# Output groups 4 to 7 and the second half of x1 one step later, output copies ahead of query features, query transposes ahead of the tail's projection

## The chip, the cores and the metric

The kernel runs on one core of a Trainium2 chip. The metric is the device time of one execution in microseconds (us); three executions of the kernel before gave 849.75, 851.21 and 847.88 us, median 849.75.

The core has a matrix engine (TensorE, in the profile PE for its matmuls and PEld for its weight loads), VectorE (DVE), ScalarE (ACT), GpSimd (POOL) and SyncE (SP, which here only issues DMAs). Each engine runs its own instructions in program order; between engines there are only semaphores. So an instruction that waits holds up all that stands behind it on its engine.

## The reference

Three layers in a row, on a batch of 4, with 576 tokens, 8 heads of 64 and a model width of 512:

```python
def phi(x):                                # feature map, for q and for k
    proj = einsum('bhsd,df->bhsf', x, w_phi)            # 64 -> 128
    proj = proj - max(abs(proj), axis=-1)
    return concat([exp(proj), exp(-proj)])              # 256 features
kv = einsum('bhsf,bhsd->bhfd', phi(k), v);  z = sum(phi(k), axis=2)
attn = (phi(q) @ kv) / (phi(q) @ z + 1e-6)

h = relu(x @ w_in)                         # 512 -> 1024
conv_out = 3-tap convolution of h along the tokens, per channel
x = (h * sigmoid(conv_out)) @ w_out        # 1024 -> 512

u = x + (x.T @ U @ V).T                    # mixes tokens, rank 32
out = u + relu(u @ w_ch1) @ w_ch2          # 512 -> 2048 -> 512
```

## The kernel before

**Numbers.** Every fp32 product is made of three passes of a rounded format (fp32r): a value is split into `hi`, its rounding, and `lo`, the rest, and `three` (lines 1075 to 1078) adds hi times hi, hi times lo and lo times hi in PSUM. So nearly every result that TensorE has to read again is first copied from PSUM to a `hi` tile by ScalarE and then subtracted into a `lo` tile by VectorE; only then may TensorE go on with it.

**Stages.** The first stage (up to 71 us) is attention alone. Then attention runs interleaved with the gated layer and the token mixing of the batches before it (71 to 385 us), the last batch's gated layer follows, and from about 450 us on only the last layer is left.

**Ticks.** The first stages are written by hand as ticks. In every tick each engine's program has a fixed list of calls, and each call belongs to a group g (a pair of heads, 16 in all, 5 ticks apart). In group g's ticks TensorE projects two key parts (`K0`, `K1`), a tail of 64 query and 64 key rows (`TL`), and two query parts (`Q0`, `Q1`). `tp_use` says which transpose is made in a tick: a group's queries (`"q"`, tile `qr` to PSUM tile `tpb`) in the tick `TL`, its tail (`"t"`) one tick before that. A result of a tick is copied by ScalarE (`transposed_high`, `xq_hi`) and VectorE (`transposed_low`, `xq_lo`) in the next tick. For the tail VectorE also makes `nm` (maxima, L828) and `dt` (the difference, L843).

**Batch steps.** Each of the batches b = 0, 1, 2 has 20 ticks of its own for the gated layer and the mixing, numbered m = 0 to 19, from tick 26, 46 and 66 on. In every tick TensorE calls `mlp(b, m, piece)` with pieces 0, 1 and 2: pieces 0 and 1 ahead of the tick's projection, piece 2 behind its projection and transposes. What a piece does is set by tables and by `out_parts`:

- m = 0 to 7: hidden units, 24 matmuls a half.
- `out_parts`: the eight output groups e = 0 to 7 (four column blocks, two token halves each), 24 matmuls of 288 columns each (`mb<-g_hi,woutr`). Groups 4 to 7 all use one PSUM bank, so each waits (`s_ox`) until ScalarE has copied the one before out to `x1` (`out_evac`, in the profile `ACTIVATE x<-mb`).
- `X1_AT`: x1 is transposed back, in two halves of the channels g = 0 and 1, each in three parts i = 0, 1, 2 (`mb<-ident,x`, L1229), all three into the same bank: part 1 waits for `s_xml`, VectorE's `xt_lo` of part 0, and part 2 for that of part 1. Half 1 needs all eight output groups to have been copied.
- `TU_AT`: x1 times U (`mb<-xt_hi,u_st`, ten matmuls), then ScalarE's and VectorE's `mix`.
- `HU_AT`: four products with V per half (`mb<-v_hi,mix`), each added to x1 by VectorE (`add_hu`, L917).

The last of these three batches (b = 2) has its own rules: half 1 is not mixed in these ticks, and groups 6 and 7 stand in halves at m = 14 to 17.

**ScalarE at m = 10.** The tick finishes output groups 0 and 1. On ScalarE `query_features` (the exponentials `qf`) stands ahead of `mlp(b, m, 0)`, which copies the two groups out; on TensorE output group 2 waits in piece 2 of that tick for the first of these copies.

Of the kernel before, what the change touches and what calls it, by code (L numbers as in the profile page):

```python
# [5 lines left out]
def program(nc: bass.Bass, q, k, v, w_phi, w_in, conv_w, w_out, U, V, w_ch1, w_ch2, out):  # L6
# [4 lines left out]
    B, H, S, D = q.shape  # L11
# [4 lines left out]
    J1 = FF1 // P  # L16
# [38 lines left out]
    K0, K1, TL, Q0, Q1 = range(PERIOD)  # L55
# [40 lines left out]
    def tp_use(tick):  # L96
        for kind, offset in (("o", T_OUT), ("q", T_Q), ("k", T_K), ("t", T_TAIL)):
            if here(tick, offset) is not None:
                return kind, here(tick, offset)
        return None  # L100
# [7 lines left out]
    def unit_at(tick):  # L108

        g, u = divmod(tick, PERIOD)  # L110
        return (g, u) if 0 <= g < NP else (None, None)
# [8 lines left out]
    def out_parts(b, m, piece):  # L120

        if b == B - 2 and 14 <= m < 18:
            e, part = 6 + (m - 14) // 2, m % 2
            return [(e, part * J1 // 2, (part + 1) * J1 // 2)] if piece == 0 else []
        if 12 <= m < 16:
            return [(m - 8, 0, J1)] if piece == 0 else []
        if m == 8 or m == 9:
            part = (0, J1 // 2) if m == 8 else (J1 // 2, J1 - 1)
            return [(piece, *part)] if piece < 2 else []
        if m == 10:  # L130
            return [[(0, J1 - 1, J1), (1, J1 - 1, J1)], [], [(2, 0, J1)]][piece]
        if m == 11 and piece < 2:
            return [(m - 8, 0, J1 // 2)] if piece == 0 else [(m - 8, J1 // 2, J1)]
        return []
# [4 lines left out]
    GC = C // 2  # L139
    XP = 3  # L140
    X1_AT = {(12, 0): (0, 0), (12, 1): (0, 1), (13, 1): (0, 2),
             (15, 2): (1, 0), (16, 1): (1, 1), (17, 0): (1, 2)}
    TU_AT = {(14, 0): 0, (17, 2): 1}
    HU_AT = {(14, 2): (0, (0,)), (15, 0): (0, (1,)), (15, 2): (0, (2,)), (16, 1): (0, (3,)),
             (18, 1): (1, (0,)), (18, 2): (1, (1,)), (19, 2): (1, (2, 3))}

    HU_LAST = {(15, 0): (0, (0, 1, 2)), (16, 0): (0, (3,))}

# [19 lines left out]
    with ctx:  # L168
# [118 lines left out]
        s_phi_ld, s_const_ld, s_const_rdy = sem("phi_ld"), sem("const_ld"), sem("const_rdy")  # L287
# [302 lines left out]
        def _(act):  # L590
# [36 lines left out]
            def key_features(g, u):  # L627
                act.wait_ge(s_dif, PERIOD * g + u + 1)
                act.wait_ge(s_con, max(0, 3 * (g - 1) + u + 1))
                if u == TL:  # L630
                    exp2([feat_t[KROWS, :, s, :] for s in range(2)], dt[KROWS, :, :], s_exk)
                else:
                    exp2([feat[:, u, :, s, :] for s in range(2)], dk[:, u, :, :], s_exk)
# [43 lines left out]
            def mlp(b, m, piece):  # L677
                if 0 < m < J1 and piece < 2:
                    relu(b, m, piece, M[:, piece, :])
                if m == 0 and piece == 1:  # L680
                    for half in range(2):
                        relu(b, 0, half, M[:, half, :])
                if (m, piece) in X1_AT:
                    g, i = X1_AT[m, piece]
                    if beside(b, g):
                        x1_high(b, g, i, M[:, mix_bank(g), :])
                for e, _, last in out_parts(b, m, piece):
                    if last == J1:
                        out_evac(b, e, M[:, out_bank(e), :])
                if (m, piece) in TU_AT:  # L690
                    g = TU_AT[m, piece]
                    if beside(b, g):
                        mix_high(b, g, M[:, mix_bank(g), :])
# [16 lines left out]
            for tick in TICKS:  # L710
                b, m = mlp_at(tick)
                use = tp_use(tick - 1)
                if use is not None:
                    transposed_high(*use)
                g, u = unit_at(tick - 1)
                if b is None and g is not None and u == K0:
                    key_features(g, u)
                for half in range(2):
                    g = here(tick, FM0 + half)
                    if g is not None:  # L720
                        query_features(g, half)
                if tick == MLP0:
                    act.wait_ge(s_const_ld, 16 * 7)
                if (b, m) == (0, J1):
                    act.wait_ge(s_const_rdy, 2)
                mlp(b, m, 0)
                g, u = unit_at(tick - 1)
                if (b is not None or u != K0) and g is not None and u <= TL:
                    key_features(g, u)
                mlp(b, m, 1)  # L730
                g = here(tick, 4)
                if g is not None:
                    key_values(g)
                if 0 <= m < J1:
                    first_tap(b, m)
                if 1 <= m <= J1:
                    tanh(b, m - 1)
                mlp(b, m, 2)


            b = B - 1
# [69 lines left out]
        def _(dve):  # L811
# [107 lines left out]
            def mixing(b, m, piece):  # L919
                if (m, piece) in X1_AT:  # L920
                    g, i = X1_AT[m, piece]
                    if beside(b, g):
                        x1_low(b, g, i, M[:, mix_bank(g), :])
                if (m, piece) in TU_AT:
                    g = TU_AT[m, piece]
                    if beside(b, g):
# [145 lines left out]
        def _(pe):  # L1072
# [16 lines left out]
            def transposes(kind, g):  # L1089
                n = TPN[kind, g]  # L1090
                if n:
                    pe.wait_ge(s_xl, n)
                if kind in "kq":
                    raw, ld = (kr, s_kld) if kind == "k" else (qr, s_qld)
                    pe.wait_ge(ld[g % 2], 32 * (g // 2 + 1))
                    for t in range(TM):
                        last = nc.tensor.transpose(TP[:, t * P:(t + 1) * P], raw[:, g % 2, t, :, :].rearrange("p h d -> p (h d)"), ident[:, :])
                if kind == "t":
                    pe.wait_ge(s_tld[g % 2], 32 * (g // 2 + 1))
                    last = nc.tensor.transpose(TP[:, 0:P], tl[:, g % 2, :, :].rearrange("p h d -> p (h d)"), ident[:, :])  # L1100
                if kind == "o":
                    pe.wait_ge(s_num, g + 1)
                    pe.wait_ge(s_kvd, min(g + 2, NP))
                    for t in range(TM):
                        last = nc.tensor.transpose(TP[:, t * P:(t + 1) * P], at[:, g % 2, token_slot(t), :], ident[:, :])
                    last = nc.tensor.transpose(OTAIL, at[:, g % 2, token_slot(TM), :], ident[:, :])
                last.then_inc(s_tp, 1)
# [142 lines left out]
            def mlp(b, m, piece):  # L1250
# [16 lines left out]
                for e, first, last in out_parts(b, m, piece):  # L1267
# [4 lines left out]
                    outputs(b, e, first, last, M[:, out_bank(e), :])  # L1272
                if (m, piece) in TU_AT:
                    g = TU_AT[m, piece]
# [17 lines left out]
            for tick in TICKS:  # L1292
                b, m = mlp_at(tick)
                if tick == T_K + 1:
                    for n in (2 * NF, NF):
                        mm(QN[:, 0, 0:n], feat_t[:, 0, 0, :], feat_t[:, 0, :, :].rearrange("p s f -> p (s f)")[:, 0:n],
                           start=True, stop=True)
                new = here(tick, K0 + 2)
                if b is None and new is not None:
                    contract_k(new, K0)  # L1300
                for half in range(2):
                    g = here(tick, FM0 + half)
                    if g is not None:
                        query_by_feature(g, half)

                g = here(tick, CQ0)
                if b is None and g is not None:
                    contract_q(g, 0)
                g = here(tick, CQ0 + 1)
                if g is not None:  # L1310
                    for half in range(0 if mlp_at(tick - 1)[0] is not None else 1, 2):
                        contract_q(g, half)
                g = here(tick, K0 + 3)
                if g is not None and mlp_at(tick - 1)[0] is not None:
                    contract_k(g, K0)
                g = here(tick, TL + 2)
                if g is not None:
                    contract_k(g, K1)
                    contract_k(g, TL)
                mlp(b, m, 0)  # L1320
                mlp(b, m, 1)
                g, u = unit_at(tick)
                if g is not None:
                    if tick == 0:
                        pe.wait_ge(s_phi, 2)
                    project(g, u)
                use = tp_use(tick)
                if use is not None:
                    transposes(*use)
                mlp(b, m, 2)  # L1330


            b = B - 1
# [146 lines left out]
```

## Time and profile before

| | |
|---|---|
| Median of three executions | 849.75 us (847.88 to 851.21) |
| The profiled execution's own time | 846.62 us |
| Its span, from the first to the last instruction | 844.8 us |
| PE busy | 825.8 us (98%) |
| DVE, ACT, POOL busy | 382.4, 294.4, 104.8 us |
| Attention alone | 0 to 71.4 us |
| Batch steps of b = 0 and b = 1, attention beside them | 71.4 to 175.4 and 175.4 to 280 us |
| Batch steps of b = 2 | 280 to 385 us |

A row of the timeline gives the start, the duration, the engine, the line and the operation; matmuls overlap, so the time that one takes is read from start to start. A bracket behind a row is the idle time of that engine before it, and what ended it. Output group matmuls have L1076, L1077 and L1078, as every threefold product has.

### The profile page before, as it was taken

Reading aid. Unit: us, or ns where it says so; the run is one execution under the profiler, and the core shown is the slowest. Engines: PE = TensorE matmul, PEld = TensorE weight load, DVE = VectorE, ACT = ScalarE, POOL = GpSimd, SP = SyncE. Lnnn points to the kernel's source line nnn. Section 1 sums busy time; section 2 is a strip of 40 time slices with the busy share of each in tenths; the row PEclk is TensorE's granted clock in tenths of the full one; section 3 lists DMA queues with packets and bytes.
Section 4 is the critical chain, followed back from the end, with each engine's and each line's share of the span. In section 5 each row is a group of like instructions: output and inputs, shape, how many; then the busy total and the mean of one; then the engine's idle time right before and its main releaser. Section 6 shows DMA issues by size and latency. Waiting matters only on the chain.

```text
span 844.8 us, 17312 instructions
## 1 busy us (share of the span) xinstructions
PE 825.8 (98%) x7394; PEld 809.5 (96%) x7394; DVE 382.4 (45%) x657; ACT 294.4 (35%) x597; POOL 104.8 (12%) x74
## 2 busy tenths in 40 slices
PE   7999999899998999999999999999999999999997
PEld 6889999899998999999999999999999999999997
DVE  6777883578835787349854431221212212112111
ACT  3665753457534574345433312112111111111111
POOL 1510642003300032003300010100100100010000
PEclk9999999999999999999999999999999999999999
DMA  5756623385240841427726212003001101101101
GB/s 117 178 124 204 205 66 92 94 261 168 54 130 17 282 132 33 170 100 229 250 83 186 76 38 75 1 2 101 11 1 63 50 1 50 63 1 38 38 1 37
DMA packets 99194, 80.71 MB, mean 96 GB/s; under 512 B 63408, under 2 KB 86832, under 8 KB 97072
## 3 DMA queue, kind: packets, MB, share of 16 engines
q1 hardware_dynamic: 98368, 79.44, 30.9%
q8 instruction: 58, 0.95, 0.5%
q10 hardware_dynamic: 752, 0.20, 0.1%
q14 instruction: 16, 0.13, 0.0%
HBM read 61.79 MB, written 17.83 MB: 94 GB/s over the span
## 4 chain that ended last, share of the span: by engine, by line
PE 91%; DVE 4%; issue 2%; ACT 2%; POOL 0%; ACTq 0%; DVEq 0%
PE qnb L1078 8%; PE qnb L1077 8%; PE qnb L1076 8%; PE mb L1076 7%; PE pjb L1076 6%; PE mb L1078 6%; PE mb L1077 6%; PE pjb L1078 6%; PE pjb L1077 6%; PE kvb L1083 4%; PE qnb L1083 3%; PE tpb L1076 2%; PE kvb L1078 2%; PE kvb L1076 2%; PE tpb L1078 2%
## 5 line engine op out<-in xcount | busy, mean ns | idle before, releaser
L997 DVE SCALAR_TENSOR_TENSOR c_lo<-qnb,c_hi 128x384 fp32r<-128x384 f32 x94 | 52.4, 557 | 282.8 <-ACT c_hi L771 282.8
L771 ACT ACTIVATE c_hi<-qnb 128x384 fp32r<-128x384 f32 x94 | 46.3, 492 | 294.2 <-PE qnb L1078 290.4
L1076 PE MATMUL qnb<-u_hi,w_b 128*128 128x384 f32 x384 | 129.7, 338 | 0.0
L1078 PE MATMUL qnb<-u_hi,w_b 128*128 128x384 f32 x384 | 128.4, 334 | 0.0
L1077 PE MATMUL qnb<-u_lo,w_b 128*128 128x384 f32 x384 | 128.4, 334 | 0.0
L524 POOL TENSOR_TENSOR g_lo<-cv,g_hi 128x576 fp32r<-128x576 f32 x31 | 53.9, 1739 | 250.0 <-DVE g_hi L813 242.4
L1077 PEld LDWEIGHTS qnb<-u_lo,w_b 128*128 128x128 f32 x384 | 72.2, 188 | 0.0
L1076 PEld LDWEIGHTS qnb<-u_hi,w_b 128*128 128x128 f32 x384 | 72.1, 188 | 0.0
L1078 PEld LDWEIGHTS qnb<-u_hi,w_b 128*128 128x128 f32 x384 | 72.1, 188 | 0.0
L828 DVE TENSOR_REDUCE nm<-pjb 128x4 f32<-128x512 f32 (+1 forms) x80 | 50.7, 634 | 41.9 <-PE pjb L1078 41.2
L1076 PE MATMUL mb<-x_hi,winr 128*128 128x288 f32 x224 | 68.4, 306 | 0.0
L1077 PE MATMUL mb<-x_lo,winr 128*128 128x288 f32 x224 | 66.0, 294 | 0.0
L1078 PE MATMUL mb<-x_hi,winr 128*128 128x288 f32 x224 | 65.9, 294 | 0.0
L884 DVE SCALAR_TENSOR_TENSOR cv<-hb,cw,cv 128x576 f32<-128x576 f32 x64 | 62.4, 975 | 5.1 <-ACT cv L651 4.7
L1076 PE MATMUL mb<-g_hi,woutr 128*128 128x288 f32 x208 | 63.5, 305 | 0.6 <-ACT x L592 0.6
L1076 PE MATMUL pjb<-c_hi,w_b 128*128 128x384 f32 x188 | 62.9, 334 | 0.0
L1077 PE MATMUL pjb<-c_lo,w_b 128*128 128x384 f32 x188 | 62.8, 334 | 0.0
L1078 PE MATMUL pjb<-c_hi,w_b 128*128 128x384 f32 x188 | 62.8, 334 | 0.0
L1078 PE MATMUL mb<-g_hi,woutr 128*128 128x288 f32 x208 | 61.3, 295 | 0.0
L1077 PE MATMUL mb<-g_lo,woutr 128*128 128x288 f32 x208 | 61.2, 294 | 0.0
L524 POOL TENSOR_TENSOR u_lo<-us,u_hi 128x768 fp32r<-128x768 f32 x6 | 15.6, 2608 | 317.0 <-DVE u_hi L813 317.0
L1076 PEld LDWEIGHTS mb<-x_hi,winr 128*128 128x128 f32 x224 | 42.0, 188 | 0.8
(259 smaller groups left out, 1875.2 us busy)
## 6 DMA issues: line engine op xcount, KB each, us to landing
winr<-wi_dram SPq DMA_DIRECT2D x24, 512.0 KB, 4.4
woutr<-wo_dram SPq DMA_DIRECT2D x11, 1024.0 KB, 5.0
stage<-in_moe_w_ch_dram SPq DMA_DIRECT2D x32, 256.0 KB, 4.0
us<-u_dram SPq DMA_DIRECT2D x6, 768.0 KB, 4.6
ua<-u_dram SPq DMA_DIRECT2D x6, 768.0 KB, 4.9
qr<-in_q_dram SPq DMA_DIRECT2D x32, 128.0 KB, 2.6
vt<-in_v_dram SPq DMA_DIRECT2D x32, 128.0 KB, 3.3
wi_dram<-winr SPq DMA_DIRECT2D x8, 512.0 KB, 3.6
```

What stands on the lines that cost most here:

```text
L524: return nc.gpsimd.tensor_tensor(o, a, hi, ALU.subtract)
L771: nc.scalar.activation(c_hi[:, j % CR, :], CH[j % 2][:, 0:TW], ACT.Relu).then_inc(s_chh, 1)
L828: nc.vector.tensor_reduce(nm[:, i % 2, 0:n], projected(g, u), AX.X, ALU.max, apply_absolute_value=True, negate=True).then_inc(s_nm, 1)
L884: nc.vector.scalar_tensor_tensor(out=cv[:, i % HR, :], in0=hb[:, i % HR, n:n + S], scalar=cw[:, n, j:j + 1], in1=cv[:, i % HR, :], op0=ALU ...
L997: nc.vector.scalar_tensor_tensor(out=c_lo[:, j % CR, :], in0=CH[j % 2][:, 0:TW], scalar=0.0, in1=c_hi[:, j % CR, :].bitcast(F32), op0=ALU. ...
L1076: mm(o, a_hi, b_hi, start=start, stop=False)
L1077: mm(o, a_hi, b_lo, start=False, stop=False)
L1078: return mm(o, a_lo, b_hi, start=False, stop=stop)
L1083: last = mm(o[m:m + P // 2], a[:, m:m + P // 2], b, start=start, stop=stop)
```

## The change

1. For b = 0 and 1 the output groups e = 4 to 7 stand at m = 13 to 16 instead of 12 to 15. For b = 2 they stay.
2. For b = 0 and 1 the second half of x1 moves with them: its three transposes from (15, 2), (16, 1), (17, 0) to (16, 2), (17, 0), (17, 2), the product with U from (17, 2) to (18, 0), the first two products with V from (18, 1), (18, 2) to (18, 2), (19, 0).
3. On ScalarE `mlp(b, m, 0)` comes ahead of `query_features` at m = 10, in all three batches.
4. On TensorE the transposes of a group's queries come ahead of the projection of its tail, in all 16 groups.

```diff
         if b == B - 2 and 14 <= m < 18:
             e, part = 6 + (m - 14) // 2, m % 2
             return [(e, part * J1 // 2, (part + 1) * J1 // 2)] if piece == 0 else []
-        if 12 <= m < 16:
+        if 13 <= m < 17 and b < B - 2:
+            return [(m - 9, 0, J1)] if piece == 0 else []
+        if 12 <= m < 14 and b == B - 2:
             return [(m - 8, 0, J1)] if piece == 0 else []
...
     X1_AT = {(12, 0): (0, 0), (12, 1): (0, 1), (13, 1): (0, 2),
-             (15, 2): (1, 0), (16, 1): (1, 1), (17, 0): (1, 2)}
-    TU_AT = {(14, 0): 0, (17, 2): 1}
+             (16, 2): (1, 0), (17, 0): (1, 1), (17, 2): (1, 2)}
+    TU_AT = {(14, 0): 0, (18, 0): 1}
     HU_AT = {(14, 2): (0, (0,)), (15, 0): (0, (1,)), (15, 2): (0, (2,)), (16, 1): (0, (3,)),
-             (18, 1): (1, (0,)), (18, 2): (1, (1,)), (19, 2): (1, (2, 3))}
+             (18, 2): (1, (0,)), (19, 0): (1, (1,)), (19, 2): (1, (2, 3))}
...
+                if (b, m) == (0, J1):
+                    act.wait_ge(s_const_rdy, 2)
+
+                if m == J1 + 2:
+                    mlp(b, m, 0)
                 for half in range(2):
                     g = here(tick, FM0 + half)
                     if g is not None:
                         query_features(g, half)
                 if tick == MLP0:
                     act.wait_ge(s_const_ld, 16 * 7)
-                if (b, m) == (0, J1):
-                    act.wait_ge(s_const_rdy, 2)
-                mlp(b, m, 0)
+                if m != J1 + 2:
+                    mlp(b, m, 0)
...
                 g, u = unit_at(tick)
+                use = tp_use(tick)
+                if use is not None and u == TL:
+                    transposes(*use)
                 if g is not None:
                     if tick == 0:
                         pe.wait_ge(s_phi, 2)
                     project(g, u)
-                use = tp_use(tick)
-                if use is not None:
+                if use is not None and u != TL:
                     transposes(*use)
                 mlp(b, m, 2)
```

TensorE at m = 12 of batch 0, before. `mb<-ident,x` are the x1 transposes (part 0, then part 1), `mb<-g_hi,woutr` output group 4, `pjb<-ph_hi,xq_hi` the projection `Q0`:

```order
L1083 MATMUL kvb<-vt,feat 64x65 x15
L1229 MATMUL mb<-ident,x 128x128 [waits s_ox]
L1229 MATMUL mb<-ident,x 128x128 x3
L1076 MATMUL mb<-g_hi,woutr 128x288 [waits s_wol,s_ox]
L1077 MATMUL mb<-g_lo,woutr 128x288
...
L1229 MATMUL mb<-ident,x 128x128 [waits s_xml]
L1229 MATMUL mb<-ident,x 128x128 x3
L1076 MATMUL pjb<-ph_hi,xq_hi 128x256 [waits s_xl]
```

The same place now:

```order
L1089 MATMUL kvb<-vt,feat 64x65 x15
L1235 MATMUL mb<-ident,x 128x128 [waits s_ox]
L1235 MATMUL mb<-ident,x 128x128 x3
L1235 MATMUL mb<-ident,x 128x128 [waits s_xml]
L1235 MATMUL mb<-ident,x 128x128 x3
L1082 MATMUL pjb<-ph_hi,xq_hi 128x256 [waits s_xl]
```

The 24 matmuls of output group 4 have left the place between part 0 and part 1 of x1's first half; they stand a tick later.

TensorE from the end of m = 15 to m = 17 of batch 0, before. `mb<-v_hi,mix` are the products with V, `tpb<-ident,qr` the query transposes, `xl_hi` the tail's projection, `qnb<-kvf,qf` the contraction that follows it:

```order
L1100 MATMUL tpb<-ident,tl 128x128 [waits s_tld0,s_xl]
L1229 MATMUL mb<-ident,x 128x128 [waits s_ox]
L1229 MATMUL mb<-ident,x 128x128 x3
L1246 MATMUL mb<-v_hi,mix 128x288 [waits s_u]
L1247 MATMUL mb<-v_lo,mix 128x288
L1229 MATMUL mb<-ident,x 128x128 [waits s_xml]
...
L1246 MATMUL mb<-v_hi,mix 128x288 [waits s_u]
L1247 MATMUL mb<-v_lo,mix 128x288
L1076 MATMUL pjb<-ph_hi,xl_hi 128x256 [waits s_xl]
...
L1097 MATMUL tpb<-ident,qr 128x128 [waits s_qld0,s_xl]
L1097 MATMUL tpb<-ident,qr 128x128 x3
L1083 MATMUL qnb<-kvf,qf 64x65 [waits s_kvd,s_exq]
```

The piece now, from the end of output group 7 on:

```order
L1252 MATMUL mb<-v_hi,mix 128x288 [waits s_u]
L1253 MATMUL mb<-v_lo,mix 128x288
L1103 MATMUL tpb<-ident,qr 128x128 [waits s_qld0,s_xl]
L1103 MATMUL tpb<-ident,qr 128x128 x3
L1082 MATMUL pjb<-ph_hi,xl_hi 128x256 [waits s_xl]
...
L1235 MATMUL mb<-ident,x 128x128 [waits s_ox]
L1235 MATMUL mb<-ident,x 128x128 x3
L1089 MATMUL qnb<-kvf,qf 64x65 [waits s_kvd,s_exq]
...
L1089 MATMUL kvb<-vt,feat 64x65 x15
L1235 MATMUL mb<-ident,x 128x128 [waits s_xml]
L1235 MATMUL mb<-ident,x 128x128 x3
L1082 MATMUL pjb<-ph_hi,xq_hi 128x256 [waits s_xl]
```

Between the first and the second part of x1's second half there now stand the contractions `qnb` and `kvb`, where one product with V stood; ahead of the tail's projection there now stands output group 7.

ScalarE at m = 10 of batch 0, before. `x<-mb` are the copies of output groups 0 and 1, `qf` the query features:

```order
L592 ACTIVATE x_hi<-kvb 64x64 x2
L595 ACTIVATE qf<-qnb 128x640 [waits s_cq,s_fm]
L596 ACTIVATE qf<-qnb 128x640
L592 ACTIVATE x<-mb 128x288 [waits s_ust,s_oc] x2
L595 ACTIVATE feat<-dk 128x4x128 [waits s_con,s_dif]
```

And now:

```order
L594 ACTIVATE x_hi<-kvb 64x64 x2
L594 ACTIVATE x<-mb 128x288 [waits s_ust,s_oc] x2
L597 ACTIVATE qf<-qnb 128x640 [waits s_cq,s_fm]
L598 ACTIVATE qf<-qnb 128x640
L597 ACTIVATE feat<-dk 128x4x128 [waits s_con,s_dif]
```

The two copies have passed the two exponentials, which now wait for the end of output group 1.

## Rows read from the trace of the kernel before

**Rows 1.** The page: busy time, share of the span and instructions of each engine.

```profile
PE 825.8 (98%) x7394; PEld 809.5 (96%) x7394; DVE 382.4 (45%) x657; ACT 294.4 (35%) x597; POOL 104.8 (12%) x74
```

**Rows 2.** Stages: us, busy time (instructions) per engine, clock, DMA share, GB/s.

```profile
0.00:71.40 71.40, 62.47 (x958) 55.35 (x959) 51.62 (x101) 39.29 (x82) 18.17 (x23) 1.00 0.64 154
71.40:175.40 104.00, 101.68 (x1250) 98.87 (x1248) 67.95 (x122) 54.52 (x117) 31.03 (x22) 1.00 0.41 124
175.40:280.00 104.60, 102.28 (x1254) 99.45 (x1253) 67.93 (x125) 54.47 (x117) 13.98 (x8) 1.00 0.43 127
```

**Rows 3.** Waits of weight loads, whole span: us in total, times, longest us.

```profile
PEld mb L1229 <- DVE xt_lo L816: 2.8, 2, 1.4
PEld pjb L1076 <- DVE xq_lo L816: 2.6, 5, 1.7
PEld pjb L1076 <- DVE xl_lo L816: 2.4, 2, 1.2
PEld mb L1076 <- ACT x L592: 1.2, 3, 0.4
```

**Rows 4.** Timeline, m = 15 and 16 of batch 0: start us, us, engine, operation.

```profile
159.43 0.60 PE L1229 MATMUL mb<-ident,x 128*128 128x128 f32 x4
160.70 0.69 DVE L816 TENSOR_TENSOR xt_lo<-mb,xt_hi 128x512 fp32r<-128x512 f32 x1 [1.42 <-ACT xt_hi L592]
161.44 0.42 PEld L1229 LDWEIGHTS mb<-ident,x 128*128 128x128 f32 x4 [1.38 <-DVE xt_lo L816]
161.83 0.19 PEld L1246 LDWEIGHTS mb<-v_hi,mix 128*128 128x128 f32 x1
163.33 0.19 PEld L1076 LDWEIGHTS pjb<-ph_hi,xl_hi 128*128 128x128 f32 x1 [1.20 <-DVE xl_lo L816]
```

**Rows 5.** Timeline, m = 12 of batch 0.

```profile
137.11 0.66 PE L1229 MATMUL mb<-ident,x 128*128 128x128 f32 x4
138.43 0.69 DVE L816 TENSOR_TENSOR xt_lo<-mb,xt_hi 128x512 fp32r<-128x512 f32 x1 [0.39 <-ACT xt_hi L592]
```

**Rows 6.** Timeline, m = 17 and 18 of batch 0.

```profile
167.69 0.37 PE L1076 MATMUL pjb<-ph_hi,xq_hi 128*128 128x256 f32 x1
168.49 0.60 PE L1097 MATMUL tpb<-ident,kr 128*128 128x128 f32 x4
168.87 0.39 PE L1237 MATMUL mb<-xt_hi,u_st 128*128 128x256 f32 x1
169.09 0.28 PE L1238 MATMUL mb<-xt_lo,u_st 128*128 128x256 f32 x1
169.21 0.28 PE L1237 MATMUL mb<-xt_hi,u_st 128*128 128x256 f32 x1
170.04 0.28 PE L1238 MATMUL mb<-xt_lo,u_st 128*128 128x256 f32 x1
170.25 0.34 PE L1083 MATMUL kvb<-vt,feat 128*64 128x65 f32 x4
170.77 0.43 DVE L816 TENSOR_TENSOR mix<-mb,mix 64x256 fp32r<-64x256 f32 x1 [1.96 <-ACT mix L592]
```

**Rows 7.** Timeline, m = 10 of batch 0.

```profile
124.92 0.71 ACT L595 ACTIVATE qf<-qnb 128x640 f32<-128x640 f32 x1
126.11 0.72 ACT L592 ACTIVATE x<-mb 128x288 f32<-128x288 f32 x2
126.57 0.19 PEld L1076 LDWEIGHTS mb<-g_hi,woutr 128*128 128x128 f32 x1 [0.40 <-ACT x L592]
```

**Rows 8.** Timeline, a query transpose in attention alone (group 4).

```profile
62.76 0.39 PE L1076 MATMUL pjb<-ph_hi,xl_hi 128*128 128x256 f32 x1
63.43 0.42 DVE L828 TENSOR_REDUCE nm<-pjb 128x2 f32<-128x256 f32 x1 [1.31 <-PE pjb L1078]
63.86 0.60 ACT L592 ACTIVATE xq_hi<-tpb 128x512 fp32r<-128x512 f32 x1 [1.04 <-PE tpb L1097]
64.49 0.69 DVE L816 TENSOR_TENSOR xq_lo<-tpb,xq_hi 128x512 fp32r<-128x512 f32 x1 [0.18 <-ACT xq_hi L592]
```

## The prediction

> **What bounds the kernel now.** I read the page first. TensorE is busy for 825.8 of 844.8 us [rows 1], so an edit that only moves work can save nothing but TensorE's idle time, 19 us in all, and loses whatever new wait it makes. No other engine is near half of the span.
>
> The table of stages comes second: in the two stretches in which all of the change acts, the batch steps of b = 0 and b = 1, TensorE is idle for 104.0 - 101.7 = 2.3 us and 104.6 - 102.3 = 2.3 us, and in attention alone for 8.9 us, at the full clock [rows 2]. The reader should see that the two batch steps are copies of each other: what is found in one counts twice.
>
> Third, the waits of the weight loads, since a weight load is the first thing that a waiting matmul holds up. Four of them bear on this change [rows 3]: 2.8 us in two waits for `xt_lo`, 2.4 us in two for `xl_lo`, 1.2 us in three for a copy to x1, and 2.6 us in five for `xq_lo`, these five in attention alone. Last, the timeline around each of the four, taken up below. The most that could be won from the first three is 2.8 + 2.4 + 1.2 = 6.4 us, 0.75% of 849.75.
>
> **The copies of groups 0 and 1 ahead of the query features.** At m = 10 ScalarE starts the features `qf` at 124.92, two instructions, and the two copies only at 126.11; output group 2 on TensorE, which needs the first copy, loads its weights at 126.57 after 0.40 us of idleness [rows 7]. With the copies first, the first one starts as soon as group 0's sum is complete, about 125.0, and is out 0.41 later; TensorE still reaches the place at about 126.15. The 0.40 goes, in three batches: 1.2 us [rows 3]. What is late instead is `qf`, by about 0.9 us, and behind it `feat`; both are read only by contractions in m = 12, behind two output groups of 3.2 us each, which hide it. If they were not hidden the 0.9 would come back. I take -1.2, bounds -1.3 and -0.9.
>
> **The four groups and x1's second half a step on: what goes.** In the order before, x1's second half has one product with V between its parts 0 and 1. Part 0 starts at 159.43, part 1's weights load at 161.44: 1.38 idle. Then the tail's projection waits another 1.20 for `xl_lo`, which stands behind `nm` and `dk` on VectorE [rows 4]. Now group 7 (24 matmuls, 3.3 us) stands ahead of that projection, and the contractions `qnb` and `kvb` (3.2 us) between parts 0 and 1. Both waits are covered: -2.58 a batch, -5.2 in two [rows 3].
>
> **What comes.** Part 0 and part 1 of x1's first half are now adjacent at m = 12, and part 1 writes the bank that part 0's copies read. Before, group 4 lay between. In the trace part 0 starts at 137.11 and `xt_lo` runs from 138.43 to 139.12 [rows 5]; add 0.05 for the semaphore (in [rows 4] `xt_lo` ends at 161.39 and the load starts at 161.44): 139.17. Part 0 itself keeps TensorE for 161.83 - 161.44 = 0.39 [rows 4], so it would be ready at 137.50: a new wait of 1.65 us a batch. Nothing can hide it, since all that stood there is gone. Queued behind it are the projection `Q0`, the key transposes and group 4; who waits for those (ScalarE, VectorE) has slack.
>
> Parts 1 and 2 of the second half stand in one tick now. A part to the next takes 161.44 - 159.43 = 2.01 [rows 4]. Between them stand part 1 itself, 0.39, the projection `Q0`, 168.49 - 167.69 = 0.80, and the key transposes, 168.87 - 168.49 = 0.38 [rows 6]. That makes 1.57, so a wait of 0.45.
>
> The product with U ends its chain as `mix`. From its last matmul at 170.04 to the end of `mix`, 171.20, plus 0.05, are 1.21 us [rows 6]. The first product with V now has only the projection `Q1` in between, 0.80 at most and 0.7 without transposes ahead of it, plus 0.12 for the last matmul: a wait of 0.35. And the fourth product needs the addition of the second, which on VectorE now stands behind `nm` and `dq` of `Q1`. Summed by operations of about 0.69 that is level with TensorE's arrival; I take 0.15, between 0 and 0.5.
>
> Together 1.65 + 0.45 + 0.35 + 0.15 = 2.60 a batch, 5.2 in two. The bounds of the last three waits together: 0, if ScalarE and VectorE find them covered, and 2.5 a batch, if each finds one more VectorE operation ahead. So this part of the change gives -5.2 + 5.2 = 0, bounds -1.9 (2 x (1.65 - 2.58)) and +3.1 (2 x (1.65 + 2.5 - 2.58)). The queue of SP changes nothing: the loads of `woutr` wait for groups 0 to 3, which stay.
>
> **Query transposes ahead of the tail, in attention alone.** TensorE waits there for `xq_lo` five times [rows 3]. In group 4 the projection starts at 62.76, `nm` at 63.43, `xq_hi` at 63.86, and `xq_lo` at 64.49, released by ScalarE [rows 8]. With the transposes first, `xq_hi` comes some 0.3 earlier. But VectorE runs `nm` and `dt` of the tail ahead of `xq_lo`, and these are fed by the projection, which starts four transposes later: 0.38 [rows 6] and about 0.06 of changeover, so `nm` at 63.87. Two operations of 0.42, with little overlap, put `xq_lo` at 64.7 instead of 64.49. The releaser changes from ScalarE to VectorE and the wait grows by 0.2 in each of five groups: +1.0. Bounds 0.1 a group (overlap of VectorE's operations) and 0.48 (all of the transposes passed on): +0.5 and +2.4.
>
> **The same beside the batch steps.** There nothing waits, so only the length of the sequence counts. A matmul goes from start to start in 0.12 (169.09 to 169.21), but the first one behind transposes in 0.22 (168.87 to 169.09), and a 64-wide contraction starts 0.21 behind a 256-wide matmul (170.04 to 170.25) [rows 6]. The new order has one more changeover from transposes to matmuls in nine groups (in two more it falls on the x1 transposes and cancels), 0 to 0.10 each, since a changeover behind the transposes was partly paid before. I take 0.05: +0.45, bounds 0 and +0.9.
>
> The Trainium skill, in "TensorE: Matmul & The Clock Gate", section "Step-by-step: what each phase is for", says that weight loads are pulled ahead of running matmuls, so that the next weights load beneath them. By that rule the order of transposes and projection would cost nothing, and the sum would be 0.45 lower; the trace does not agree behind transposes, with its 0.22 against 0.12 [rows 6], and I keep the row.
>
> **Sum.** -1.2 - 5.2 + 5.2 + 1.0 + 0.45 = +0.25 us. Against the profiled execution's own 846.62 (span 844.8 and 1.8 around it) that is 846.9. The median before, 849.75, is 3.1 above that execution, so I carry the difference over: 849.75 + 0.25 = 850.0.
>
> **Rivals.**
>
> *The groups cover the waits and none comes back.* Then -1.2 - 5.2 = -6.4, so 843.3. For it: the two waits of [rows 4] are real and their cover is certain. Against it: the two parts of m = 12 are adjacent and the second waits for `s_xml`, and to pass 0.5% (4.2 us) the new waits would have to stay under 2.2 us in all, where that place alone takes 3.3. It needs the change to shorten something that I don't see, such as VectorE's chain in attention.
>
> *VectorE's queue takes over at m = 17 to 19.* The second half's chain (parts 1 and 2, U, V) is squeezed into two and a half ticks, and each link passes VectorE, where `den`, `xq_lo`, `at`, `nm` and `dq` stand ahead. If each of the last three waits costs about 1.2 instead of 0.45, 0.35 and 0.15, that is 2 x 2.65 = +5.3 on top of the sum, 855.3. It decides from about 0.95 a wait on. For it: an operation is 0.69 and one ahead is enough for most of that. Against: in m = 17 the last of them, `at`, is over before the transposes of part 1 are copied, by the distances in [rows 5] and [rows 6].
>
> *The swap of transposes and tail pays in attention.* If `xq_lo` followed the earlier `xq_hi`, it would be 0.3 earlier in five groups: -1.5 instead of +1.0, so 847.5. Against: `nm` and `dt` stand ahead on VectorE. It stays within the band of no change.
>
> **How the numbers follow.** My forecast with the third rival, all of it within 0.5% (which is about what a measurement of this kernel can tell from no change): 0.80, of it 0.08 the third rival. The first rival 0.08, the second 0.10. The other 0.02 is a cost that I have not thought of, half of it on each side. So faster 0.09, same 0.80, slower 0.11. The terms' bounds sum to -1.3 - 1.9 + 0.5 + 0 = -2.7 and -0.9 + 3.1 + 2.4 + 0.9 = +5.5; not all fall on one side, and the executions before scatter by 1.7 about their median. I take 846.8 to 853.8.
>
> **What would show it.** In the changed profile: no wait of the output matmuls for the copy `x`; no wait for `xl_lo` in the batch steps; two waits of `mb<-ident,x` for `xt_lo` near 1.65 at m = 12 and two near 0.45 at m = 17; two waits of `mb<-v_hi,mix` near 0.35 for `mix`; the five waits for `xq_lo` 1.0 longer in all, with `xq_lo` no longer released by ScalarE. TensorE's idle time in the batch steps of b = 0 and b = 1 stays near 2.3. The forecast is wrong if the last three waits are above 1 or all absent, or if the first stage gets shorter.

## The result, and the profile after

The changed kernel takes 846.09 us in the median of 16 executions (845.88 to 848.06); the kernel before takes 849.52 us in 16 (846.53 to 851.53). The ratio of the two is 0.9974, with a 95% interval of 0.9963 to 0.9985: 1.3 to 3.1 us faster, clear of the noise. The forecast was 850.0 us and a range of 846.8 to 853.8, so the measured median lies outside it, by 0.7 us on the low side, while the change stays within the 0.5% that the forecast gave 0.80.

The profiled execution of the changed kernel took 846.06 us, with a span of 844.3 us. First the page of the changed kernel, which answers to [rows 1]:

```profile
PE 825.6 (98%) x7394; PEld 809.5 (96%) x7394; DVE 382.2 (45%) x657; ACT 295.1 (35%) x597; POOL 104.8 (12%) x74
```

Hardly anything has moved: the span is 0.5 us shorter than before. Next the waits of its weight loads, which answer to [rows 3] (us in total, times, longest us; the lines of the changed kernel stand six higher on TensorE, L1229 is L1235):

```profile
PEld mb L1235 <- DVE xt_lo L822: 4.3, 4, 1.6
PEld pjb L1082 <- DVE xq_lo L822: 3.4, 5, 1.8
...
PEld mb L1252 <- DVE mix L822: 0.9, 2, 0.4
...
PEld mb L1252 <- DVE x L923: 0.5, 2, 0.2
```

The waits for `xl_lo` (2.4 us) and for the copy to x1 (1.2 us) are gone. Those for `xt_lo` have grown from 2.8 to 4.3 and those for `xq_lo` from 2.6 to 3.4, and two new kinds have come, for `mix` and for an addition to x1. The timeline shows where (start us, us; the bracket is the idle time before):

```profile
137.12 0.66 PE L1235 MATMUL mb<-ident,x 128*128 128x128 f32 x4
138.44 0.69 DVE L822 TENSOR_TENSOR xt_lo<-mb,xt_hi 128x512 fp32r<-128x512 f32 x1 [0.39 <-ACT xt_hi L594]
139.18 0.42 PEld L1235 LDWEIGHTS mb<-ident,x 128*128 128x128 f32 x4 [1.65 <-DVE xt_lo L822]
...
168.24 0.20 PEld L1235 LDWEIGHTS mb<-ident,x 128*128 128x128 f32 x2 [0.51 <-DVE xt_lo L822]
...
172.55 0.19 PEld L1252 LDWEIGHTS mb<-v_hi,mix 128*128 128x128 f32 x1 [0.44 <-DVE mix L822]
...
175.32 0.19 PEld L1252 LDWEIGHTS mb<-v_hi,mix 128*128 128x128 f32 x1 [0.25 <-DVE x L923]
```

These are m = 12, 17, 18 and 19 of batch 0, and batch 1 repeats them. The new wait at m = 12 is the 1.65 us that the adjacent parts cost.

To see where the two profiled executions part, the start of a few contractions (`qnb<-kvf,qf`), which every group has, was read from both traces:

| place | before | after | after less before |
|---|---|---|---|
| group 1, attention alone | 23.40 | 23.43 | +0.03 |
| group 5, first beside the batch steps | 79.57 | 80.03 | +0.46 |
| group 6 | 106.36 | 106.85 | +0.49 |
| group 7, behind m = 10 of batch 0 | 133.92 | 133.93 | +0.01 |
| group 9, behind m = 12 to 19 of batch 0 | 184.23 | 184.45 | +0.22 |
| group 11, behind m = 10 of batch 1 | 238.51 | 238.28 | -0.23 |
| group 13, behind m = 12 to 19 of batch 1 | 288.84 | 288.79 | -0.05 |
| group 15, behind m = 10 of batch 2 | 343.10 | 342.62 | -0.48 |
| end of the span | 844.79 | 844.27 | -0.52 |

So the swap of transposes and tail costs 0.46 up to group 5, the three edits of ScalarE's order give 0.48, 0.45 and 0.43, and the shift of groups and x1's half costs 0.2 a batch. Together that is the 0.52 by which the span is shorter, while the medians differ by 3.4 us. The schedule doesn't explain the result.

What does explain it shows in the single times, which lie in heaps: close together around a few values, with nothing between. The 16 executions of the changed kernel lie in two heaps, ten between 845.9 and 846.1 and six between 847.9 and 848.1. Those of the kernel before lie in four, near 846.5 (one), 847.9 (four), 849.6 (eight) and 851.3 (three). The profiled execution of before, 846.62, was of the lowest heap, that of the changed kernel too. And the mean granted clock goes with the heap: 0.999 to 1.000 in the changed kernel's low heap, 0.995 to 0.997 in its high one. A median of such times says in which heap the middle execution lies; when heaps empty or fill, it jumps, and so the medians differ by more than the ratio says.

### The profile page after: what moved, and what is told of

It reads as the page before. It is cut to its first block, busy times and chain, and to the rows that moved or that the text cites. A ratio compares the mean times of both kernels' runs of the same rounds, so it can differ in the third digit from the quotient of the medians.

```text
span 844.3 us, 17312 instructions
## 1 busy us (share of the span) xinstructions
PE 825.6 (98%) x7394; PEld 809.5 (96%) x7394; DVE 382.2 (45%) x657; ACT 295.1 (35%) x597; POOL 104.8 (12%) x74
## 4 chain that ended last, share of the span: by engine, by line
PE 92%; DVE 4%; issue 2%; ACT 1%; POOL 0%; ACTq 0%; DVEq 0%
PE qnb L1082 8%; PE qnb L1084 8%; PE qnb L1083 8%; PE mb L1082 7%; PE mb L1083 7%; PE mb L1084 7%; PE pjb L1082 6%; PE pjb L1084 6%; PE pjb L1083 6%; PE kvb L1089 4%; PE qnb L1089 3%; PE tpb L1082 2%; PE kvb L1084 2%; PE kvb L1082 2%; PE tpb L1083 2%; PE kvb L1083 2%
```

## The experiments

Two theories went into them. Theory C: TensorE's granted clock falls to the half level (1.2 instead of 2.4 GHz) for a few us in some executions, right behind places where TensorE idles much, and the change removes such places. Theory W: only the waits and the order count.

### The kernel before once more, and each part alone

The first kernel has no edit. The other three make one part of the change each. Output groups and x1's half (the table of the products with V moves as in the change itself):

```diff
-        if 12 <= m < 16:
+        if 13 <= m < 17 and b < B - 2:
+            return [(m - 9, 0, J1)] if piece == 0 else []
+        if 12 <= m < 14 and b == B - 2:
...
-             (15, 2): (1, 0), (16, 1): (1, 1), (17, 0): (1, 2)}
-    TU_AT = {(14, 0): 0, (17, 2): 1}
+             (16, 2): (1, 0), (17, 0): (1, 1), (17, 2): (1, 2)}
+    TU_AT = {(14, 0): 0, (18, 0): 1}
```

Copies ahead of features:

```diff
+                if m == J1 + 2:
+                    mlp(b, m, 0)
                 for half in range(2):
...
-                mlp(b, m, 0)
+                if m != J1 + 2:
+                    mlp(b, m, 0)
```

Query transposes ahead of the tail:

```diff
+                use = tp_use(tick)
+                if use is not None and u == TL:
+                    transposes(*use)
...
-                if use is not None:
+                if use is not None and u != TL:
                     transposes(*use)
```

> The kernel before once more, to read each execution's granted clock. Theory C (clock): TensorE's granted clock drops to the half level for a few us in some executions; the times sit on steps some 1.7 us apart (846.5, 847.9, 849.6, 851.4 so far), and the mean granted clock falls with each step: about 0.999 at 846.6 and 0.990 near 850. A profile that falls on a higher step shows a stretch at 0.5 somewhere before 400 us. Theory W (waits alone): executions scatter for other reasons, and the granted clock is 0.999 in all of them.

> Parts 1 and 2 alone: output groups 4 to 7 and x1's second half a step on. Theory W: the schedule alone changes by 2 x (+0.22) = +0.4 us against before, and the median moves by as much, to 850. Theory C: the two stretches of idleness of 1.4 and 1.2 us within 2 us at m = 16 are gone, which bring the clock down in some executions; at an undisturbed clock +0.4, but the median 1.5 to 3 us under that of before.

> Part 3 alone: at m = 10 ScalarE copies output groups 0 and 1 out ahead of the query features. Both theories: -1.4 us in the schedule (three times 0.46). Theory W: the median is 848.1. Theory C: the median is also 1.4 under before, if the clock's drops belong to m = 16 or to attention alone; below 847 if they belong to m = 10.

> Part 4 alone: query transposes ahead of the tail's projection. Schedule: +0.5 us in attention alone and +0.02 in each later group, +0.7 in all. Theory W: the median is 850.2. Theory C: the same, if the clock's drops belong to m = 16; if they belong to attention alone, where TensorE idles most, the median moves by a whole step of 1.7 us to either side.

| kernel | executions | times, heap by heap | median | ratio to before (95%) |
|---|---|---|---|---|
| before again | 12 | 846.6 x2, 848.0, 849.3 to 849.5 x5, 851.3 to 851.5 x4 | 849.50 | 1.0006 (0.9989 to 1.0024) |
| groups alone | 12 | 846.7 to 847.0 x7, 848.6 to 849.1 x5 | 846.90 | 0.9980 (0.9966 to 0.9995) |
| copies alone | 12 | 845.1, 846.5 x3, 848.0 to 848.2 x6, 850.0, 850.4 | 848.07 | 0.9989 (0.9975 to 1.0003) |
| swap alone | 12 | 846.9 x2, 848.7 to 848.8 x2, 849.7 to 850.5 x8 | 849.85 | 1.0007 (0.9991 to 1.0023) |

The profiled executions of the three parts were of the lowest heap. Their spans are 845.0 for the groups, 843.3 for the copies and 845.1 for the swap, against 844.8: +0.2, -1.5 and +0.3. By the schedule the groups cost 0.2; yet with them alone nothing is left at 848.0, 849.5 and 851.4, only one step some 2 us above the lowest times, and the median falls by 2.6. The copies lower every heap by 1.4 and leave all four standing. The swap raises the lowest by 0.3 and leaves times up to 850.5. So the heaps at 849.5 and 851.4 belong to what the groups moved.

The mean granted clock of the twelve executions of "before again" falls from heap to heap: 0.999 at 846.6, 0.997 at 848.0, 0.995 at 849.5 (0.990 was expected near 850) and 0.991 at 851.4. Theory W had expected 0.999 in all of them.

The profile of "before again" fell on the second heap (848.03) and shows what such an execution has in it. Stretches of that execution (us, busy time of PE, PEld, DVE, ACT and POOL, then the granted clock, DMA share, GB/s):

```profile
266.50:268.40 1.90, 0.93 (x8) 0.70 (x7) 1.20 (x3) 0.83 (x2) 0.00 (x0) 1.00 0.01 2
268.40:271.90 3.50, 3.50 (x59) 3.17 (x58) 1.81 (x4) 1.33 (x3) 0.00 (x0) 0.51 0.33 75
271.90:275.00 3.10, 3.10 (x69) 3.00 (x68) 2.10 (x5) 0.99 (x3) 0.00 (x0) 1.00 0.02 5
```

The clock is at full before 268.4, at half for 3.5 us, and at full again. This is what TensorE did ahead of it, in the same execution:

```profile
265.90 0.42 PEld L1229 LDWEIGHTS mb<-ident,x 128*128 128x128 f32 x4 [1.38 <-DVE xt_lo L816]
267.79 0.19 PEld L1076 LDWEIGHTS pjb<-ph_hi,xl_hi 128*128 128x128 f32 x1 [1.20 <-DVE xl_lo L816]
```

They are m = 16's two waits of batch 1, the same two that [rows 4] shows for batch 0. The span of that execution is 846.2, that is 1.4 us above the 844.8 of the execution in which the clock held.

### The waits filled, nothing moved

To part the idleness from the order, matmuls whose results nothing reads were put into the two waits. They go to columns of a PSUM bank that are free at that point, and TensorE has to wait there in any case.

```diff
+            def fill(n):
+                for _ in range(n):
+                    mm(KVT[:, 4 * VW + P:512], ph_hi[:, 0:P], ph_hi[:, 0:512 - 4 * VW - P], start=True, stop=True)
...
                     g, i = X1_AT[m, piece]
+                    if (m, piece) == (16, 1) and beside(b, g):
+                        fill(12)
...
+                    if m == 16 and b < B - 2:
+                        fill(10)
                     project(g, u)
```

> The kernel before with 12 and 10 matmuls of 124 columns, whose results nothing reads, put into TensorE's two waits at m = 16 of batches 0 and 1, and nothing moved. The waits themselves stay as long. Theory C (the half clock follows the two waits at m = 16): at an undisturbed clock the same 846.6 as before, give or take 0.3, but the steps at 849.5 and 851.4 are gone: fastest and median 846.6 to 847, at most one step left (about 848.5), as in the kernel with the groups moved. Theory W (only the schedule matters): the same times as before, median 849.5 with steps up to 851.4.

Measured: 846.4 to 847.2 x6 and 848.3 to 848.7 x6, median 847.75, ratio 0.9970 (0.9955 to 0.9985). The span of the profiled execution is 844.8, and every group's contraction starts within 0.1 us of where it started before. Nothing is shorter by the schedule, and the heaps at 849.5 and 851.4 are gone. The median was expected at 847 at most; it lies above, since six of the twelve executions took the one step that is left. Its stretch at the same place:

```profile
263.00:265.85 2.85, 2.85 (x27) 2.85 (x26) 1.05 (x2) 2.26 (x5) 0.00 (x0) 1.00 0.05 11
265.85:268.40 2.55, 2.55 (x23) 2.51 (x23) 1.95 (x5) 0.73 (x2) 0.00 (x0) 1.00 0.06 14
```

TensorE is busy throughout, where the kernel before is busy for 1.88 of 3.00 and 1.60 of 2.60 us:

```profile
263.00:266.00 3.00, 1.88 (x16) 1.65 (x14) 1.17 (x3) 2.26 (x5) 0.00 (x0) 1.00 0.05 10
266.00:268.60 2.60, 1.60 (x12) 1.38 (x13) 1.82 (x4) 0.90 (x2) 0.00 (x0) 1.00 0.06 13
```

This is the run that decides. The order and the schedule are those of before, and only the idleness at m = 16 is gone: theory W is out, and theory C stands.

> The same matmuls in the waits, and the copies of output groups 0 and 1 ahead of the query features. Both theories: 1.4 us under the run with the filled waits alone. Theory C: 845.1 in most executions and at most one step above it (847.0), so under the changed kernel, whose fastest is 845.9, by 0.8. Theory W: steps as before, median near 848.1.

It is the kernel above with the copies ahead of the features. Measured: 845.0 to 845.2 x6 and one 847.2 in 7 executions, median 845.09, ratio 0.9948 (0.9926 to 0.9969). As expected, and at an undisturbed clock it is 0.8 us under the changed kernel (845.1 against 845.9) without moving a group.

### Which step is left

All kernels so far, with the groups moved or the waits filled, keep one step of about 2 us.

> The changed kernel without the swap of query transposes and tail projection. The swap costs 0.47 us in attention alone by the trace and some 0.3 less later, so both theories: 0.4 to 0.7 under the changed kernel at an undisturbed clock, 845.4. Theory C: one step of 1.9 above it in some executions, as in the changed kernel, if that step has nothing to do with the swap.

Measured: 845.3 to 845.5 x5 and 847.1 to 847.7 x7, median 847.14, ratio 0.9965 (0.9948 to 0.9981). The lowest heap lies 0.6 under the changed kernel's, so the swap of the transposes is the part that loses. The share of the upper heap (7 of 12 here, 12 of 28 in the changed kernel) can't be told apart with so few. Its profile fell on the upper heap:

```profile
10.87 1.35 PEld L1089 LDWEIGHTS kvb<-vt,feat 128*64 128x64 f32 x24 [2.10 <-ACT feat L598]
```

```profile
8.00:10.80 2.80, 1.00 (x9) 0.77 (x7) 2.51 (x4) 1.13 (x3) 0.00 (x0) 1.00 0.63 142
10.80:14.30 3.50, 3.42 (x39) 3.24 (x39) 0.90 (x4) 1.33 (x4) 0.00 (x0) 0.52 0.72 154
```

A wait of 2.10 us at the start of attention, and behind it 3.5 us at half the clock. The groups behind it lie 1.8 us later than with the clock held. In the profiled execution of the kernel before the same wait stands at the same place, and the clock is 1.00 in both stretches: as at m = 16, the wait is followed by the half clock in some executions only.

The upper heap itself has two parts. 847.11 and 847.17, the profiled one, have a mean granted clock of 0.997, the five from 847.45 to 847.73 have 0.995, the five low ones 0.999. One stretch of 3.5 us at half takes 3.5 / 2 / 845 = 0.002 off the mean. By this estimate the five had two such stretches in place of one, at a price of about 2.1 us in place of 1.8; no trace here caught the second. The changed kernel's upper heap parts in the same way (0.997 and 0.995).

> The changed kernel once more, to find where its remaining step (848.0 in 6 of 16 executions) comes from. Theory C: if the profile falls on that step, it shows a stretch at 0.5 of some 3.4 us right behind a place where TensorE idles much: attention alone before 25 us (waits of 2.1 and 1.8 us), or the wait of 1.4 us at m = 12. Theory W: no such stretch.

Measured: 845.9 to 846.1 x6, 847.7 to 848.1 x6, median 846.93, ratio 0.9963 (0.9947 to 0.9980). With half of the executions in each heap the median falls between them. (The wait at m = 12 is 1.65 us, not the 1.4 of this expectation.) Its profile fell on the lower heap, so the changed kernel's own upper step was not seen in a trace. The next run shows it from the other side.

```diff
+                if tick in (2, 3):
+                    for _ in range(16 if tick == 2 else 12):
+                        mm(QN[:, 0, 0:2 * NF], ph_hi[:, 0:P], ph_hi[:, :], start=True, stop=True)
                 if b is None and new is not None:
                     contract_k(new, K0)
```

> The changed kernel with 16 and 12 matmuls of 256 columns, whose results nothing reads, in TensorE's first two waits of attention alone (2.1 us at 10.8 us, 1.8 us at 14.5 us). Theory C: the step of 1.9 us that 12 of the changed kernel's 28 executions show is a half clock behind the first of these waits, as in the profile of the kernel without the swap; it goes, and all executions lie at 846.0 to 846.3. Theory W: the waits don't bear on it, and four or five of twelve stay at 848.

Measured: 845.6 to 846.7 x10, and 847.2 and 847.3, median 846.29, ratio 0.9962 (0.9947 to 0.9977). The heap at 848 is gone. So the step comes from the start of attention; as both waits were filled together, the run doesn't tell which of them brings it. The expectation was too neat, though: ten times are spread over 1.1 us where the low heap lay within 0.3, and two lie another 0.5 above. It isn't the half clock, as those two have a mean granted clock of 0.999 and 1.000. Part of it lies outside of the span: the time is 1.8 to 2.6 us above the span here, where it was 1.8 in the kernel before. What brings it, no run here shows.

> The kernel before with the copies ahead of the query features and all four places filled: the two waits at m = 16 of batches 0 and 1 and the first two of attention alone. Theory C: every execution at 845.1, no steps; ratio to before 0.9945. Theory W: steps as before.

Measured: 844.8 to 845.8 in 10 executions, median 845.16, ratio 0.9952 (0.9936 to 0.9968). No steps, but again a spread of 1.0 us. It is 0.9 us under the changed kernel's median and 4.4 under that of before. Against the kernel with only the waits at m = 16 filled and the copies (845.09) it gains nothing in the median; it only has no execution at 847, and none in ten can't be told from one in seven.

### One wait of the two, one batch of the two

> The kernel before with only the first of the two waits at m = 16 filled (12 matmuls ahead of x1's part 1), the wait of 1.2 us for xl_lo left idle. If a single wait of 1.2 us doesn't bring the clock down, as the single one of 1.4 us at m = 12 of the changed kernel seems not to, the times are those of the run with both filled: 846.5 and 848.5. If it does, the steps at 849.5 and 851.4 stay.

> The mirror of the run before it: the wait of 1.4 us for xt_lo left idle, the one for xl_lo filled with 10 matmuls. Same reading: 846.5 and 848.5 only, if it takes both waits together; 849.5 and 851.4 stay, if one is enough.

The edits are the lines above with one of the two `fill` calls left out. First alone: 846.4 to 846.6 x7, 848.2 to 848.8 x5. Second alone: 846.4 x8, 848.2 to 848.7 x4. Both are free of 849.5 and 851.4, where 18 of the 33 executions of the kernel before in the same series lie (849.4 to 849.8 and above 851). So one wait of 1.4 us or one of 1.2 us did not bring the clock down in these 24 executions; it took both, whose ends lie 1.9 us apart.

```diff
-                    if (m, piece) == (16, 1) and beside(b, g):
+                    if (m, piece) == (16, 1) and b == 0:
                         fill(12)
...
-                    if m == 16 and b < B - 2:
+                    if m == 16 and b == 0:
                         fill(10)
```

> The two waits at m = 16 filled in batch 0 alone; batch 1 keeps its own idle. If each batch is a place of its own, worth 1.45 us, the times are sums of one step of 1.45 and the step of 1.9 to 2.1 of attention: 846.5, 848.0, 848.5 and 850.0 or so, and none at 849.5 (two of 1.45) or 851.4 (all three). If only batch 1 has it, all of before's steps stay.

> The same in batch 1 alone, batch 0 left idle. Both places alike: the same times as the run before. Only batch 1 has it: 846.5 and 848.5 alone, as with both filled.

The second has `b == 1` in both lines. Filled in batch 0: 846.4 to 846.5 x6, 848.0, 848.3, 848.6 to 848.7 x3, 849.75. Filled in batch 1: 846.4 to 846.6 x3, 847.8 to 848.4 x5, 849.7 to 850.0 x3, 850.7. Medians 847.24 and 848.11, ratios 0.9981 (0.9966 to 0.9996) and 0.9985 (0.9972 to 0.9998). Neither has a time between 849.4 and 849.6 or above 851, where 15 of the 23 executions of the kernel before in this series lie. And each has times that one step of 1.45 and one of attention make up, 846.5 + 1.45 + 1.9 = 849.9. So batches 0 and 1 each have a place; the one of batch 0 was not caught in a trace. The four heaps of before are then 846.6, 846.6 + 1.45 = 848.0, 846.6 + 2 x 1.45 = 849.5, and with attention's 1.9 on top 851.4, where the times lie. One step of each kind makes 849.9, so the upper end of the third heap can hold such executions as well.

## Why the prediction was wrong

**The step that failed is the last one of the sum**, where the sum, worked out from the profiled execution, was put on top of the median: "The median before, 849.75, is 3.1 above that execution, so I carry the difference over". That took the 3.1 us for something that all kernels have. It was two stretches at half clock: in most executions of that heap both at m = 16, 1.45 us each, in some perhaps one there and one at the start of attention. The change takes away what brings those at m = 16. It leaves the one at the start of attention, which 12 of the changed kernel's 28 executions show, so where its median falls is in part luck: 846.09 in the first 16, 846.93 in the 12 after them, and that one is just within the range. The signs were there ahead: three executions from 847.88 to 851.21, none of which was as low as the profiled one at 846.62, and a profile whose clock was 1.00 in every stretch [rows 2]. The stages of [rows 2] showed an execution of a kind that the median isn't made of. And what the prediction had named as signs of being wrong (the last three waits above 1 or absent, a shorter first stage) did not come: all of them were about waits.

**The two waits at m = 16** were priced at the idle time that they show, 2.58 us a batch, and that was right for an execution at full clock. The term was blind to the second price: in executions where the clock falls behind them they cost 1.45 us more.

**Output groups and x1's half.** The new waits were forecast at 1.65, 0.45, 0.35 and 0.15 a batch, and are 1.65, 0.51, 0.44 and 0.25: right in place, releaser and size, 0.25 short in all. The forecast of 0 for this part came out as about +0.2 a batch, in the changed kernel and in the run with this part alone (whose span grows by only 0.2 in all, as its group 1 starts 0.15 earlier). TensorE's idle time in each of the two batch steps is 1.9 us, where the prediction said near 2.3.

**Copies ahead of query features.** Forecast -1.2, measured -1.36 in the changed kernel (0.48, 0.45 and 0.43). The wait was read as 0.40, counted from the end of the load before it [rows 7]. Without the wait the load stands here, in the changed kernel:

```profile
126.58 0.19 PEld L1082 LDWEIGHTS mb<-g_hi,woutr 128*128 128x128 f32 x1
```

The load before it starts at 126.51 and takes 0.14, so the next one starts 0.07 behind its start, before its end. The wait held it up for 0.07 more than its idle time says, 0.46 to 0.47. What was moved behind, `qf` and `feat`, cost nothing that shows, as expected.

**Swap in attention alone.** Forecast +1.0 with bounds of 0.5 and 2.4, measured +0.46 by group 5, and +0.43 in the kernel with the swap alone: under the lower bound. The mechanism was right: VectorE, not ScalarE, now releases `xq_lo`. This is a timeline of the changed kernel, to be held beside [rows 8]:

```profile
63.83 0.60 ACT L594 ACTIVATE xq_hi<-tpb 128x512 fp32r<-128x512 f32 x1 [0.63 <-PE tpb L1103]
64.19 0.42 DVE L834 TENSOR_REDUCE nm<-pjb 128x2 f32<-128x256 f32 x1 [1.70 <-PE pjb L1084]
64.65 0.42 DVE L849 TENSOR_TENSOR dt<-pjb,nm 128x256 f32<-128x256 f32 x1
64.99 0.68 DVE L822 TENSOR_TENSOR xq_lo<-tpb,xq_hi 128x512 fp32r<-128x512 f32 x1
65.72 0.19 PEld L1082 LDWEIGHTS pjb<-ph_hi,xq_hi 128*128 128x128 f32 x1 [0.40 <-DVE xq_lo L822]
```

Before, the last of these lines was:

```profile
65.24 0.19 PEld L1076 LDWEIGHTS pjb<-ph_hi,xq_hi 128*128 128x128 f32 x1 [0.23 <-DVE xq_lo L816]
```

`xq_hi` ends at 64.43 and `xq_lo` starts only at 64.99, as soon as `dt` lets it. From `nm` to `xq_lo` it is 0.80 us, where the forecast had 0.84, and `nm` comes 0.39 later than before, counted from the first of the two moved pieces (62.76 before, 63.13 now), where the forecast had 0.44. So `xq_lo` comes 0.13 later and not 0.2. The idle time grew by more, 0.17 here and 0.8 in the five groups [rows 3], close to the 1.0 that was forecast; but TensorE arrives at the wait 0.05 us earlier in the new order, and from one such wait to the next it takes 12.88 us now where it took 12.76.

**The same beside the batch steps.** Forecast 0.05 in each of nine groups, measured 0.03 between groups 5 and 6; in the kernel with the swap alone the lag of 0.43 at group 5 is 0.33 at group 15, so nothing was added in all. Here the rule of the Trainium skill ("TensorE: Matmul & The Clock Gate", "Step-by-step: what each phase is for"), by which the order would cost nothing, was nearer than the row that I kept.

**The rivals.** The first, that no new wait comes back, is false: they all came, and that its 843.3 lies on the side of the result is chance. VectorE's queue at m = 17 to 19 was the second: false too, since the waits are 0.51, 0.44 and 0.25, where it decided from 0.95 on. The third, a swap that pays, is false. None of them was about the clock, and that is the gap: each rival priced a wait by its length.

## What to carry to other kernels

Before a forecast is tied to a profiled execution, compare its time with the single times: if it lies at their lower end and they form heaps, the profile shows an execution in which something did not happen, and a change can be worth a heap. Where TensorE idles twice within a few us, price the place by its idle time and by a half-clock stretch behind it, and where the wait can't be removed, matmuls that nobody reads are a cheap test and also a cure. A change made of several parts is worth taking apart even when it wins: here the swap lost 0.3 to 0.6 us of what the others gave.

## What the hardware showed that I had not expected

- Two waits of 1.38 and 1.20 us, with 0.7 us of work between, brought the clock to 0.5 for 3.5 us in some executions and not in others of the same kernel, at a price of 1.4 to 1.45 us a place. Either wait alone did not, in 24 executions. In one trace the clock fell right behind a wait of 2.10 us at the start of attention, for 3.5 us, at 1.8 us.
- A single wait of 1.65 us at m = 12 of the changed kernel brought no step of 1.45 in its 28 executions.
- The Trainium skill says in "TensorE: Matmul & The Clock Gate", section "A second HAM failure mode: psum-queue depth-cycling", that in one kernel, which cycles through PSUM banks, frequent short idle times between groups of matmuls took the engine's clock down and up again. The trace of "before again" agrees that short ones can: neither wait at m = 16 was longer than 1.38 us.
- Filling waits with matmuls didn't lengthen the schedule: 844.8 us of span with and without 44 of them.
